# Fourier mixing and two feed-forward layers on one core: the column step of layer 1 in two blocks of rows for each five sides

### What does this kernel compute?

```python
X = np.fft.rfft(x, axis=1)                     # x: 2 x 3008 x 256
y = np.fft.irfft(X * (filt_r + 1j * filt_i), n=3008, axis=1)
h = y.reshape(6016, 256) @ w_in                # layer 1: 256 -> 2048 -> 256
z = (np.maximum(h, 0) + alpha * np.minimum(h, 0)) @ w_out
h2 = np.maximum(z @ w2_in, 0)                  # layer 2
out = (h2 * h2) @ w2_out
```

### What does the change do?

In the kernel before, the blocks of 128 rows lie end to end, so that the one from row 128 to 256 has parts of four sides (188 columns). After it, each five sides (240 rows) are covered by two blocks: rows 0 to 128 and rows 112 to 240, the second with zeros in the constant for the 16 rows that the first has already. Each has parts of three sides (141 columns). A group takes two such pairs and a last block with the rows behind the tenth side, five blocks as before. The load becomes three transfers instead of two: the first blocks of both pairs, the second blocks of both, and the last. The constant has 282 columns instead of 611.

```diff
-Y_REST = {12 * HROWS % P: Y_AT[BLOCKS], 11 * HROWS % P: Y_AT[BLOCKS] + 2 * N1}
-Y_COLS = Y_AT[BLOCKS] + 3 * N1
+Y_ROWS, Y_LATE = 5 * HROWS, 5 * HROWS - P
+Y_WIDE = 3 * N1
...
-                src, full = v_rows[FIRST[g] // SEQ][first_side(g) * HROWS:first_side(g) * HROWS + rows, :], rows // P
-                sp.dma_start(vc[:, 0:full, :], src[0:full * P, :].rearrange("(b p) d -> p b d", p=P)
-                             ).then_inc(vc_loaded, 16)
-                sp.dma_start(vc[:, full, :], src[rows - P:rows, :]).then_inc(vc_loaded, 16)
+                src = v_rows[FIRST[g] // SEQ]
+                for late in range(2):
+                    sp.dma_start(vc[:, 0:4, :].rearrange("p (b n) d -> p n b d", n=2)[:, late, :, :],
+                                 src[first:first + 2 * Y_ROWS, :].rearrange("(b r) d -> r b d", r=Y_ROWS)
+                                 [late * Y_LATE:late * Y_LATE + P, :, :]).then_inc(vc_loaded, 16)
+                sp.dma_start(vc[:, 4, :], src[first + rows - P:first + rows, :]).then_inc(vc_loaded, 16)
...
-                pe.wait_ge(vc_loaded, 128 + 32 * g)
+                pe.wait_ge(vc_loaded, 128 + 48 * g)
                 for half in range(KD):
-                    for b in range(full + 1):
-                        begin = (lo + b * P // HROWS) * N1
-                        if b < full:
-                            sides, first_col = BLOCK_SIDES[b % BLOCKS], Y_AT[b % BLOCKS]
-                            stop = begin + (sides[1] - sides[0]) * N1
-                        else:
-                            first_col, stop = Y_REST[rest], (lo + count) * N1
-                        t0, t1 = max(at, begin), min(at + 2 * HALF[g], stop)
-                        col = first_col + t0 - begin
+                    for b in range(5):
+                        late = b % 2
+                        low, high = 5 * (b // 2) + 2 * late, 5 * (b // 2) + 2 * late + 3
+                        col = late * Y_WIDE
+                        if b == 4:
+                            low, high = 10, count
+                            col = 2 * Y_WIDE - (high - low) * N1
+                        t0, t1 = max(at, begin + low * N1), min(at + 2 * HALF[g], begin + high * N1)
+                        col += t0 - (begin + low * N1)
                         mm = pe.matmul(y_ps[half][:, t0 - at:t1 - at], vc[:, b, half * P:(half + 1) * P],
-                                       const_y_sb[:, col:col + t1 - t0], start=(b == 0), stop=(b == full),
+                                       const_y_sb[:, col:col + t1 - t0], start=(b == 0), stop=(b == 4),
                                        skip_group_check=True)
```

More of the change, by code:

```diff
@@ L74 @@
 VC_PAIRS = 6
-Y_AT = [sum(N1 * (e - a) for a, e in BLOCK_SIDES[:b]) for b in range(BLOCKS + 1)]
-Y_REST = {12 * HROWS % P: Y_AT[BLOCKS], 11 * HROWS % P: Y_AT[BLOCKS] + 2 * N1}
-Y_COLS = Y_AT[BLOCKS] + 3 * N1
+Y_ROWS, Y_LATE = 5 * HROWS, 5 * HROWS - P
+Y_WIDE = 3 * N1
 VC_FIRST = 8
@@ L216, in spectral_mix_two_ffn @@
         const_full = sb(ctx, "const_full", [P, FULL_COLS])
-        const_y_sb = sb(ctx, "const_y_sb", [P, Y_COLS])
+        const_y_sb = sb(ctx, "const_y_sb", [P, 2 * Y_WIDE])
         sign_sb = sb(ctx, "sign_sb", [P, K1])
@@ L438, in load_vc @@
                 sp.wait_ge(y_done, g * KD)
-                rows = side_count(g) * HROWS
-                src, full = v_rows[FIRST[g] // SEQ][first_side(g) * HROWS:first_side(g) * HROWS + rows, :], rows // P
-                sp.dma_start(vc[:, 0:full, :], src[0:full * P, :].rearrange("(b p) d -> p b d", p=P)
-                             ).then_inc(vc_loaded, 16)
-                sp.dma_start(vc[:, full, :], src[rows - P:rows, :]).then_inc(vc_loaded, 16)
+                rows, first = side_count(g) * HROWS, first_side(g) * HROWS
+                src = v_rows[FIRST[g] // SEQ]
[4 more added lines that the diff above has]
+                sp.dma_start(vc[:, 4, :], src[first + rows - P:first + rows, :]).then_inc(vc_loaded, 16)
             def store_c(dst, stored, g):
@@ L1093, in y_group @@
             def y_group(g):
-                at, lo, count = FIRST[g] % SEQ, first_side(g), side_count(g)
-                full, rest = divmod(count * HROWS, P)
-                pe.wait_ge(vc_loaded, 128 + 32 * g)
+                at, count = FIRST[g] % SEQ, side_count(g)
+                begin = first_side(g) * N1
+                pe.wait_ge(vc_loaded, 128 + 48 * g)
                 for half in range(KD):
-                    for b in range(full + 1):
-                        begin = (lo + b * P // HROWS) * N1
-                        if b < full:
-                            sides, first_col = BLOCK_SIDES[b % BLOCKS], Y_AT[b % BLOCKS]
-                            stop = begin + (sides[1] - sides[0]) * N1
-                        else:
-                            first_col, stop = Y_REST[rest], (lo + count) * N1
-                        t0, t1 = max(at, begin), min(at + 2 * HALF[g], stop)
-                        col = first_col + t0 - begin
+                    for b in range(5):
[7 more added lines that the diff above has]
+                        col += t0 - (begin + low * N1)
                         mm = pe.matmul(y_ps[half][:, t0 - at:t1 - at], vc[:, b, half * P:(half + 1) * P],
-                                       const_y_sb[:, col:col + t1 - t0], start=(b == 0), stop=(b == full),
+                                       const_y_sb[:, col:col + t1 - t0], start=(b == 0), stop=(b == 4),
                                        skip_group_check=True)
@@ L1278, in _constants @@
     y[1, 1:] = -(w * s1.T)[1:]
[L1279 to L1283, removed]
+    y = np.kron(np.eye(5), y.reshape(HROWS, N1))
+    late = y[Y_LATE:, 2 * N1:].copy()
+    late[:P - Y_LATE, :] = 0
+    y = np.concatenate([y[:P, :Y_WIDE], late], axis=1)
     blob = np.zeros((P, C_COLS), np.float32)
```

### Where does the old version spend its time?

One profiled execution on the slowest core, in us unless ns is written; L12 is line 12 of the kernel. 1 busy time (PEld: TensorE's weight loads), 2 busy tenths in 40 slices (PEclk: granted clock), 3 DMA queues, 4 the chain that ended last, 5 costly groups with the idle time before them and its releaser, 6 DMA issues.

```text
span 1115.9 us, 17238 instructions
## 1 busy us (share of the span) xinstructions
PE 1107.9 (99%) x6921; PEld 989.4 (89%) x6921; DVE 961.0 (86%) x1099; ACT 662.8 (59%) x785; POOL 651.7 (58%) x479
## 2 busy tenths in 40 slices
PE   9999999999999999999999999999999999999998
PEld 8578999998999989999889999999999999999997
DVE  4758999999988898898988898898888888888887
ACT  5966666666655555656555555556555555555653
POOL 0836687777856566666657455455555555455453
PEclk9999999999999999999999999999999999999999
DMA  9972225144020331321319510110110110110100
GB/s 251 277 212 78 82 57 137 50 117 135 21 81 6 134 114 45 114 83 61 110 64 331 192 38 1 38 38 1 38 38 1 38 38 1 38 37 1 38 20 19
DMA packets 57432, 88.46 MB, mean 79 GB/s; under 512 B 4616, under 2 KB 44808, under 8 KB 57352
## 3 DMA queue, kind: packets, MB, share of 16 engines
q1 hardware_dynamic: 57152, 87.20, 25.5%
q10 hardware_dynamic: 200, 0.15, 0.0%
HBM read 54.04 MB, written 33.29 MB: 78 GB/s over the span
## 4 chain that ended last, share of the span: by engine, by line
PE 93%; DVE 4%; POOL 1%; ACT 1%; issue 1%; DVEq 0%; ACTq 0%; POOLq 0%
PE bank L1133 15%; PE bank L1138 15%; PE bank L1134 15%; PE bank L1172 13%; PE bank L1161 13%; PE bank L1159 13%; PE bank L1110 2%; DVE g_lo L908 1%; PE bank L980 1%; PE bank L1033 1%; PE bank L1035 1%; DVE g_raw L923 1%; PE bank L1006 1%; PE bank L1012 1%; PE bank L971 1%
## 5 line engine op out<-in xcount | busy, mean ns | idle before, releaser
L607 POOL TENSOR_TENSOR g_raw<-g_raw 128x250 f32<-128x250 f32 (+1 forms) x191 | 281.6, 1474 | 391.4 <-DVE g_raw L933 391.4
L908 DVE TENSOR_TENSOR g_lo<-g_raw,g_hi 128x1750 fp32r<-128x1750 f32 (+1 forms) x191 | 424.0, 2220 | 45.4 <-ACT g_hi L619 44.8
L743 ACT ACTIVATE g_raw<-bank 128x500 f32<-128x500 f32 (+1 forms) x384 | 226.4, 591 | 320.0 <-PE bank L1138 280.2
L619 ACT ACTIVATE g_hi<-g_raw 128x1750 fp32r<-128x1750 f32 (+1 forms) x191 | 318.8, 1669 | 51.1 <-POOL g_raw L610 49.6
L1161 PE MATMUL bank<-g_hi,w_lo 128*128 128x250 f32 (+1 forms) x1337 | 320.1, 279 | 0.0
L1159 PE MATMUL bank<-g_hi,w_hi 128*128 128x250 f32 (+1 forms) x1337 | 319.5, 279 | 0.0
L1133 PE MATMUL bank<-in_hi,w_hi 128*128 128x500 f32 (+1 forms) x768 | 302.3, 394 | 2.0 <-DVE g_raw L923 2.0
L1134 PE MATMUL bank<-in_hi,w_lo 128*128 128x500 f32 (+1 forms) x768 | 298.3, 388 | 0.0
L1161 PEld LDWEIGHTS bank<-g_hi,w_lo 128*128 128x128 f32 x1337 | 252.8, 189 | 7.5
L1159 PEld LDWEIGHTS bank<-g_hi,w_hi 128*128 128x128 f32 x1337 | 252.5, 189 | 7.4
L610 POOL TENSOR_TENSOR g_raw<-g_raw 128x250 f32<-128x250 f32 (+1 forms) x191 | 248.4, 1301 | 15.0
(11 more groups left out here) (89 smaller groups left out, 615.1 us busy)
## 6 DMA issues: line engine op xcount, KB each, us to landing
filt_b<-filt SPq DMA_DIRECT2D x36, 256.0 KB, 5.0
v_rows<-v_out_b SPq DMA_DIRECT2D x24, 256.0 KB, 4.5
vc<-v_rows SPq DMA_DIRECT2D x11, 512.0 KB
w_rows<-s_hi SPq DMA_DIRECT2D x8, 704.0 KB, 4.7
w_rows<-s_lo SPq DMA_DIRECT2D x8, 704.0 KB, 3.8
w_hi<-w_rows SPq DMA_DIRECT2D x8, 704.0 KB, 4.5
w_lo<-w_rows SPq DMA_DIRECT2D x8, 704.0 KB, 6.4
w_raw<-w SPq DMA_DIRECT2D x8, 512.0 KB, 6.5
```

The lines of the kernel that those rows point to most:

```text
L607: pool.tensor_tensor(g_raw[:, r, T2, 0:h], g_raw[:, r, B22, 0:h], g_raw[:, r, T1N, 0:h], ALU.add).then_inc(t2_ready, 1)
L619: return act.activation(dst, src, ACT.Copy)
L743: act.activation(g_raw[:, r, 2 * j:2 * j + 2, 0:h], h_ps[j][:, 0:2 * h].rearrange("p (j d) -> p j d", j=2), ACT.Relu, scale=-1.0 if n < SL ...
L908: dve.tensor_tensor(g_lo[:, q, B11:T4 + 1, 0:h], g_raw[:, q, B11:T4 + 1, 0:h], g_hi[:, q, :, 0:h], ALU.subtract).then_inc(g_lo_ready, 1)
```

### How long did it take before?

| | |
|---|---|
| time, median of 3 | 1117.18 us (1116.93 to 1118.42) |
| the profiled execution: its time, its span | 1117.87 us, 1115.9 us |
| PE busy | 1107.9 us, 99% |
| weight loads busy (overlap PE) | 989.4 us, 89% |
| DVE busy | 961.0 us, 86% |
| ACT, POOL busy | 662.8 us, 651.7 us |
| chain that ended last | PE 93%, DVE 4% |
| L1110 (the column step) on that chain | 2% |
| granted clock | 1.0 |

### Did it help?

New time over old: 0.9985, so close to no change.

| | before | after |
|---|---|---|
| time, median of 22 runs each | 1117.70 us (1116.74 to 1118.42) | 1116.03 us (1115.29 to 1116.67) |
| ratio | | 0.9985, 95% interval 0.9980 to 0.9991 |
| the profiled execution: its time, its span | 1117.87 us, 1115.9 us | 1116.56 us, 1114.8 us |
| PE busy | 1107.9 us | 1107.0 us |
| column step (11 steps of 20 instructions), sum on the chain | 26.80 us | 25.18 us |

What follows compares the result with a forecast made beforehand. The prediction took TensorE as the limit: 1.8 us saved in the column step, the added transfer free, VectorE's waits cutting the gain to 1.4 us. It forecast 1115.8 us, range 1114.2 to 1117.8.

Steps and rivals of the forecast that it cites:

- TensorE's own stream passes the saving on to the end: Column step of groups 1 to 11: it lies whole on the chain of waits, so its saving shortens the kernel unless another engine binds.
- The price of a column: Column step: 1.9 ns a column, 47 columns worth about 90 ns a half; 0.16 us a group, 1.8 us in all.
- The haircut for VectorE: Later groups, after 380 us: waits on VectorE swallow some of TensorE's saving, leaving a gain of 1.4 us instead of 1.8.
- The added transfer: Loads before each group: one more issue, about 0.5 us of SyncE's queue, free given some 13 us of slack before group 6.
- The way to the other side: Later tiles move and VectorE gets less time: a few more 1 us waits, 1118 us; slower by over 0.2% given 0.08.

### Why was the prediction right, and where two of its terms were off?

**The cause of the gain.** TensorE streams fewer columns in the column step (the 20 instructions in which `y_group` computes a group's token columns), and TensorE is what the kernel waits for there. Over the 11 groups its products had 7024 columns for each of two halves and have 6546; 956 columns fewer at 1.67 ns each are 1.59 us. The 11 steps on the chain of waits fell from 26.80 to 25.18 us, by 1.62, and the time by 1.67 (1117.70 to 1116.03 us, ratio 0.9985, 0.9980 to 0.9991). With the 47 columns put back as zeros, and all else new, the kernel took 1117.83 us, the time of before. I had forecast 1115.8 us and a gain of 1.4 us, and that TensorE's own stream passes the saving on to the end; that held. That the forecast time lies 0.2 us from the measured one is in part luck: I counted from 1117.18 us, the median of three runs, and that of 22 is 1117.70. Counted from there a gain of 1.4 us gives 1116.3.

**The price of a column was too high.** I divided a whole step, 2.42 us, by its columns and got 1.9 ns; I took 0.16 us a group from it, 1.8 in all; the steps lost 1.62. Widening one block from 141 to 282 columns gave 1.67 ns. The mean was too high because it shares out time that no column takes: the products with 34 to 128 columns stand in the same step, and each of their instructions lasts 108 ns however few its columns are, as the kernel with all blocks at 94 columns or fewer showed (20 instructions in 2.16 us). With that floor the step of before comes out: four instructions each for 141, 188, 141, 128 and 34 columns are 4 x (118 + 157 + 118 + 108 + 108) ns = 2.44 us, where 2.42 were measured. I read the floor as the weight load in front of each instruction, which agrees in size and was not varied. A marginal price is not the mean. It is right here only because 188 and 141 columns, two instructions of 157 and 118 ns, both lie above that floor. Had the block gone from 94 to 47 columns, nothing would have come of it by this floor. In three groups the fourth block grew by 13 columns, as I said, and the step fell there by 0.13 to 0.14 us instead of 0.14 to 0.16.

**The haircut for VectorE was wrong.** I took 0.4 us off since 6.4% of the chain after 380 us was one line of VectorE. The starts of the steps came closer by 0.13 to 0.17 us in each of ten groups, late ones too: nothing was lost. The profile after still has VectorE's line at 6.4% of that chain:

```profile
by line: PE bank L1135 13.7%; PE bank L1136 13.3%; PE bank L1140 13.2%; PE bank L1174 11.9%; PE bank L1163 11.8%; PE bank L1161 11.8%; DVE g_lo L910 6.4%; PE bank L1112 4.9%; DVE g_raw L925 3.0%; DVE ct L899 1.3%; DVE ct L895 1.3%; DVE s_ra
```

A line's share of the chain says that the work passed through it, not that it would swallow a saving elsewhere. My reading, argued and not tested by itself, is that VectorE starts such a stretch from what TensorE gave it, so that a column step that ends earlier moves the whole stretch forward. TensorE waited 2.2 us for VectorE in the whole span before and 2.0 after. The limit lies elsewhere and farther off: freeing 0.44 us a group (the fifth product left out) and 0.9 us (two left out) took 5.0 and 9.8 us off, all or nearly all; freeing 1.84 us (four left out) took 15.9 of 20.1 us off, and 4.0 us of what is missing were lost between 99 and 330 us, where the second batch's transform runs. There TensorE stood still for VectorE five times, 2.9 us in all, instead of once, 1.1 us. The chain of waits of that stretch leads mostly through GpSimd (32.5% in four of its lines), from which I take it that GpSimd held VectorE up; that is a reading and not a test, and 2.2 us of the loss are explained by no wait. The two errors, 0.2 us too much for the columns and 0.4 taken off for VectorE, partly cancelled; that too is luck.

**The added transfer was free, as forecast.** The kernel before with three transfers took 1117.32 us, ratio 0.9998 (0.9989 to 1.0007), and its ten groups from first to last column step took 458.20 us against 458.29. The slack is some 12 us before group 6: issued by 323.8 us, used at 335.46. How little would do wasn't found out, as a later slot for the loads left their issue where it was.

**The way to the other side** that I named, other addresses for every later tile and a shorter rest for VectorE, didn't come: with the constant back at its old size the kernel took 1116.00 us (0.9986), and with 0.9 us a group less on TensorE (two of the five products left out) it still waited for VectorE three times, 2.0 us in all behind the first column step, as in the kernel after. More waits, of 0.3 to 0.7 us, came only with 1.84 us a group taken away.

### What carries over to other kernels?

Price a change of width from the margin and not from the mean of a stretch: here an fp32 product with 128 columns of weights costs two instructions, each the larger of 0.83 ns a column and 108 ns, so that columns count only above about 130 (an estimate, 108 / 0.83; 94 and 141 were the nearest sizes measured by themselves), and below that only fewer products help. Whether a saving survives is read from the distances between the starts of a recurring step, group by group; with them a change of 0.15% is explained although single executions differ by as much. A share on the chain of waits is no measure of how much a neighbour will swallow; remove a larger piece and see where the distances stop following.

### What did the runs show of the hardware?

The floor was missing from my prediction: an fp32 product of 34 to 64 columns costs as much as one of 94 (0.22 us for its two instructions) and 0.02 us less than one of 141; the fifth product of each half, a twelfth of the columns, is 5.0 us of the kernel.
